# Reordering slot 0's y passes, VectorE's table work and GpSimd's row fetch in a routed expert kernel

## What was changed

Slot 0's y passes are reordered: the 16 passes with the high part HH come first, and the 8 with HL last, behind the reading of the slot table; with that the first y pass waits for HH only. VectorE computes both halves of HL behind the table, reads its slot registers next, writes slot 0's output, splits slot 1's rows, and computes the rows' table `ROWS` only then. GpSimd reads the number of slots behind `table_ready`, and in its loop issues the next fetch in front of the scatter of the slot before, where it was behind it. The number of matmuls and of elementwise operations stays the same.

```diff
@@ tensor
+            def y_hi(steps):
+                for n in steps:
+                    f = n // 2
+                    ww = (EH2[0], EL2[0])[n % 2]
+                    nc.tensor.matmul(PS[4][:, :], HH[:, f, :], ww[:, f * D:f * D + D], start=n == 0, stop=False)
+
+            def y_lo():
+                for f in range(FT):
+                    last = nc.tensor.matmul(PS[4][:, :], HL[:, f, :], EH2[0][:, f * D:f * D + D],
+                                            start=False, stop=f == FT - 1)
+                return last
...
             pe.wait_ge(elo_done, N2)
-            pe.wait_ge(hlo_done, 1)
+            pe.wait_ge(hhi_done, 1)
             pe.wait_ge(out_ready, 1)
-            y_passes(0, range(6))
+            y_hi(range(8))
             h_transposed(1, 0)
-            y_passes(0, range(6, 12))
+            pe.wait_ge(hhi_done, 2)
+            y_hi(range(8, 16))
             pe.wait_ge(table_ready, 1)
             n, first = slot_table(pe)
             pe.wait_ge(hlo_done, 2)
-            y_passes(0, range(12, 24)).then_inc(y_done, 1)
+            y_lo().then_inc(y_done, 1)
             x_slot(1, PS[5])
@@ vector
             place_rows(tail)
-            h_lo(0, 0)
...
             nc.vector.tensor_copy(RT[0:1, 2 * NE + 1:3 * NE + 1], x_at[0:1, :]).then_inc(table_ready, 1)
 
+            h_lo(0, 0)
+            h_lo(0, 1)
+            dve.wait_ge(table_ready, 1)
+            n, first = slot_table(dve)
+
+            def out_rows(s):
+                dve.wait_ge(osb_free, s + 1)
+                nc.vector.tensor_copy(OIDX[:], META[:, 1:2]).then_inc(oidx_done, 1)
+                dve.wait_ge(y_done, s + 2)
+                nc.vector.tensor_scalar(OSB[:], PS[4][:, :], META[:, 0:1], None,
+                                        ALU.mult).then_inc(out_ready, 1)
+
+            out_rows(0)
+            x_lo(1, PS[5])
+            dve.wait_ge(out_ready, 2)
+            meta_now(1)
+
...
             nc.vector.tensor_copy(ROWS[:], TB[0][0:1, 0:NS]).then_inc(rows_table, 1)
 
-            h_lo(0, 1)
-
-            def out_rows(s):
...
-            out_rows(0)
-            n, first = slot_table(dve)
-            dve.wait_ge(out_ready, 2)
-            x_lo(1, PS[5])
-            meta_now(1)
@@ gpsimd
             x_load(row)
+            pool.wait_ge(table_ready, 1)
+            total = pool.value_load(RT[0:1, 2 * NE:2 * NE + 1], min_val=NT, max_val=NSLOT)
             pool.wait_ge(rows_table, 1)
-            total = pool.value_load(RT[0:1, 2 * NE:2 * NE + 1], min_val=NT, max_val=NSLOT)
-            rows_out(0)
             with pool.Fori(1, total) as s:
                 row = pool.value_load(ROWS[0:1, ds(s + 1, 1)], min_val=0, max_val=NE * CAP - P)
                 pool.wait_ge(meta_done, s + 1)
                 x_load(row)
+                rows_out(s - 1)
                 pool.wait_ge(scattered, 16 * s)
                 pool.sem_inc(osb_free, 1)
-                rows_out(s)
+            rows_out(total - 1)
             pool.wait_ge(scattered, 16 * total)
```

## What the kernel has to compute

```python
logits = np.einsum('bsd,de->bse', x, w_gate)
local_gate = 1.0 / (1.0 + np.exp(-np.einsum('bsd,de->bse', x, w_local).squeeze(-1)))
for b in range(B):
    prev_e = -1
    for s in range(S):
        fresh_e = int(np.argmax(logits[b, s]))
        e = fresh_e if s == 0 or local_gate[b, s] < 0.5 else (prev_e if prev_e >= 0 else fresh_e)
        prev_e = e
        p = softmax(logits[b, s])
        h = np.maximum(x[b, s] @ w1[e], 0.0)
        out[b, s] = p[e] * (h @ w2[e])
# B, S, D, E, F = 2, 768, 512, 8, 1024
```

## Baseline

| | |
|---|---|
| median of 3 runs | 496.33 us (495.97 to 496.57) |
| profiled execution, its own time | 495.54 us |
| profiled execution, span | 493.9 us |
| granted TensorE clock, mean | 0.954 of full speed |
| TensorE matmul busy | 442.5 us (90%) |
| VectorE busy | 263.0 us (53%) |
| ScalarE busy | 222.3 us (45%) |
| GpSimd busy | 52.6 us (11%) |
| TensorE's share of the chain that ended last | 76% |
| DMA's share of that chain | 9% |

### Its profile

How to read it: one execution, slowest core, us unless ns; L and a number is a source line. 1 busy time by engine, 2 the same in 40 slices (tenths; PEclk the granted TensorE clock), 3 DMA queues, 4 the chain that set the end, 5 groups by cost and what they waited for, 6 DMA issues and landing times.

```text
span 493.9 us, 9990 instructions
## 1 busy us (share of the span) xinstructions
PE 442.5 (90%) x3792; PEld 367.9 (74%) x3792; DVE 263.0 (53%) x596; ACT 222.3 (45%) x332; POOL 52.6 (11%) x70
## 2 busy tenths in 40 slices
PE   2675669999999999999999689999999999999991
PEld 2553548899898998989987467777777777777771
DVE  3577882354625646257585537223822374646851
ACT  2446652633636446364571145123622373727740
POOL 0001000000010100101001211111110111111110
PEclk9989557999999999999999979999999999999996
DMA  8899749835081360811901298310741175665700
GB/s 312 315 324 386 256 158 361 323 133 210 0 315 72 125 259 0 326 58 49 356 1 44 77 382 280 136 31 18 235 171 35 44 223 202 193 222 159 240 29 11
DMA packets 23728, 87.34 MB, mean 177 GB/s; under 512 B 3150, under 2 KB 3278, under 8 KB 23696
## 3 DMA queue, kind: packets, MB, share of 16 engines
q1 hardware_dynamic: 18048, 70.87, 39.6%
q0 software_dynamic: 5360, 16.04, 9.2%
q10 hardware_dynamic: 288, 0.02, 0.0%
HBM read 55.34 MB, written 32.62 MB: 178 GB/s over the span
## 4 chain that ended last, share of the span: by engine, by line
PE 76%; DMA 9%; DVE 6%; issue 4%; ACT 1%; DVEq 0%; POOL 0%; POOLq 0%; SPq 0%; ACTq 0%
PE PS L609 16%; PE PS L592 15%; PE PS L465 14%; PE PS L498 13%; PE PS L481 7%; DMA XR<-expert_rows 4%; PE PS L600 2%; PE PS L519 2%; PE PS L577 2%; DMA RAW<-wmix 2%; DMA QK<-tiles 1%; DMA VV<-tiles 1%; PE PS L509 1%; PE PS L418 1%; DMA CO<-consts 1%
## 5 line engine op out<-in xcount | busy, mean ns | idle before, releaser
L1087 DVE TENSOR_TENSOR EL<-ERAW,EH 128x1024 fp32r<-128x1024 f32 x56 | 66.5, 1217 | 2.9 <-ACT EH L784 2.9
L784 ACT ACTIVATE EH<-ERAW 128x1024 fp32r<-128x1024 f32 x56 | 57.5, 1056 | 11.1 <-PE PS L609 8.8
L609 PE MATMUL PS<-EH,HH 128*128 128x512 f32 x128 | 54.3, 425 | 4.7 <-DVE HL L1155 3.1
L1155 DVE TENSOR_TENSOR HL<-PS,HH 128x512 fp32r<-128x512 f32 x32 | 22.1, 690 | 67.9 <-ACT HH L798 67.9
L465 PE MATMUL PS<-XHI,WHI 128*128 128x256 f32 x192 | 56.3, 293 | 0.9 <-issue 0.9
L592 PE MATMUL PS<-EH,XSH 128*128 128x512 f32 x128 | 53.2, 415 | 3.4 <-DVE XSL L1093 3.4
L465 PE MATMUL PS<-XHI,WLO 128*128 128x256 f32 x192 | 54.9, 286 | 0.0
L465 PE MATMUL PS<-XLO,WHI 128*128 128x256 f32 x192 | 54.8, 285 | 0.0
L592 PE MATMUL PS<-EL,XSH 128*128 128x512 f32 x128 | 51.6, 403 | 0.0
L592 PE MATMUL PS<-EH,XSL 128*128 128x512 f32 x128 | 51.5, 403 | 0.0
L609 PE MATMUL PS<-EL,HH 128*128 128x512 f32 x128 | 50.5, 394 | 0.0
(11 more groups left out here) (151 smaller groups left out, 811.0 us busy)
## 6 DMA issues: line engine op xcount, KB each, us to landing
ERAW<-wexp SPq DMA_DIRECT2D x56, 512.0 KB, 5.3
expert_rows<-ZR SPq DMA_DIRECT2D x6, 4112.0 KB, 13.8
QK<-tiles SPq DMA_DIRECT2D x12, 768.0 KB, 6.9
VV<-tiles SPq DMA_DIRECT2D x12, 520.0 KB, 6.4
RAW<-wmix POOLq DMA_DIRECT2D x10, 512.0 KB, 6.0
XR<-expert_rows POOLq DMA_DIRECT2D x17, 257.0 KB, 4.6
CO<-consts SPq DMA_DIRECT2D x1, 340.0 KB, 5.1
rows_out<-OSB,OIDX POOLq DMA_INDIRECT x16, 5.6
```

What stands on the lines that cost most here:

```text
L609: last = nc.tensor.matmul(PS[4][:, :], x[:, f, :], ww[:, c:c + D], start=n == 0, stop=n == 23)
L784: nc.scalar.activation(expert_part(EH1, EH2, w, c), ERAW[c][:], ACT.Copy).then_inc(ehi_done, 1)
L1087: nc.vector.tensor_tensor(expert_part(EL1, EL2, w, c), ERAW[c][:], expert_part(EH1, EH2, w, c).bitcast(F32), ALU.subtract).then_inc(elo_do ...
L1155: nc.vector.tensor_tensor(HL[:, 4 * part:4 * part + 4, :].rearrange("p k n -> p (k n)"), PS[2 + part][:, :], HH[:, 4 * part:4 * part + 4, ...
```

## Timing with the edit

Run time went down by 1.2%.

| | before | after |
|---|---|---|
| median, 4 runs each | 496.45 us (495.97 to 497.2) | 489.13 us (489.03 to 489.83) |
| ratio, 95% interval | | 0.9882 (0.9836 to 0.9928) |
| profiled execution, own time / span | 495.54 / 493.9 us | 489.2 / 487.6 us |
| granted clock, mean | 0.954 | 0.945 |

A forecast was written before the change was run, and what follows sets the result against it. The prediction took TensorE to set the pace where the change acts: 496.3 - 1.7 (slot 1's start) - 2.7 (clock) - 1.5 (row fetch) = 490.4 us, or 493.1 us with the clock falling. It predicted 490.8 us, range 489.2 to 494.2.

The forecast's parts named there:

- The fetch: Later slots: row fetch issued before y ends, some 3 us earlier, covering the 1.5 us of waits for XR.
- Slot 1: Gap before slot 1: VectorE's seven register reads move in front, so slot 1 begins near 284.5, 1.7 us gained.
- The gap in slot 0's y passes: TensorE's 3.1 us idle in slot 0: its reading of eight counts, not HL, holds it; no gain.
- The clock: Slot 1's first 18 matmuls: clock stays at 2.4 GHz after the shorter gap, chance 0.6, 2.7 us gained.
- its way to slower: Scatter holds each slot's output rows 0.1 us, late rows' table delays slot 2's fetch 3 us, clock falls: 497.5 us.

## Afterwards

### Why the prediction was right, and where its terms were off

The time fell mainly because the later slots no longer wait for their rows, and next because slot 1 starts earlier. With the row fetch alone put in front of the scatter the kernel took 492.6 us beside 494.0 us (ratio 0.9951, 0.9916 to 0.9986). In every trace with the new fetch order the stretch from slot 2 to slot 15 took 166.8 to 167.1 us, in every trace with the old one 169.3 to 170.6 us, with no exception among fourteen. Of the 6.3 us between the two profiled executions that is 2.67 us; 1.81 us come from slot 1's earlier start, 0.90 us from the clock in slot 1, and 0.97 us lie in front of the change and are chance.

The fetch was predicted to be issued some 3 us earlier, which it was (3.7 us), and to give 1.5 us, where it gave 2.7 us. The term was mis-sized because the listed wait of the matmuls for XR was taken as the whole cost. A late fetch costs its wait and about 0.2 us more, as the four transposes that come late take 0.61 to 0.66 us instead of 0.44 us, and two of the five late fetches delay only the weight loads, which have a line of their own (the loads' wait for XR is 3.6 us, 5 times). By estimate, 1.5 us and five times 0.2 us make about 2.5 us. The distance between slots shows the cost directly: 12.8 us undisturbed, and 13.96, 13.01, 13.31 and 13.28 us at four of the late ones; the fifth lies in slot 14, which took 13.52 us and takes 13.37 us after the change.

Slot 1 was predicted to start 1.7 us earlier and started 1.8 us earlier. Its first matmul came 2.1 us behind its transposes instead of 4.0 us, while the transposes themselves began no earlier against the work in front of slot 0 (15.4 us behind it, 15.2 us before). The reason given, that VectorE's register reads (seven by the prediction, in truth eight, the first beside the writing of slot 0's output) stood between slot 0's output and slot 1's low part, holds: with VectorE's order changed alone, slot 1 followed its transposes by 2.0 us instead of 4.0 us. That they are in front now is free, as VectorE was idle there.

The gap in slot 0's y passes was predicted to give nothing: TensorE's reading of the slot counts, not HL, held the passes, and would leave most of the idle time in place, only later. The first half agrees with the trace before, where the reads ended at 279.2 us, HL at 278.88 us, and the passes went on at 279.30 us. The second half was wrong. The reads start as soon as the table is written and run beside the matmuls already issued: after the change they lie from 275.0 to 278.0 us while passes ran until 277.1 us. So the idle time did not move, it shrank: the wait behind the reads is 1.0 us, with one of 0.7 us for HH in front, instead of 3.1 us. Eight passes instead of twelve are left behind the reads (0.95 us less), and the reads end 0.25 us earlier, as the table no longer waits for the first half of HL; the last y pass ended 1.2 us earlier against the work in front of slot 0. The time isn't seen to change through it, for a reason that the prediction lacked: slot 1's rows land only then. TensorE stood 1.16 us for them. With the old order of the y passes put back into the changed kernel, slot 1 started as early (17.3 against 17.4 us behind the last matmuls in front of slot 0 that all these kernels share), and the kernel's ratio was 0.9907 beside 0.9915 and 0.9911 of the changed kernel on two other chips. The reorder alone moved slot 1 by 0.9 us, through VectorE's order of before, and gave a ratio of 0.9995 (0.9961 to 1.003). The two halves of the change overlap; their gains don't add.

The clock was predicted to hold with a chance of 0.6 and to give 2.7 us if it did. In the profiled execution it fell again, to 1.2 GHz, for about 3.4 us instead of 7: the first 18 matmuls took 6.01 us, 6.89 us before and 4.20 us at full clock. It fell in all four traces of the changed kernel (three as it is, one with its rows' table moved). The value was mis-sized as well: in the changed kernel a held clock bought only 0.2 us in one trace and 0.7 us in another (slot 1 in 14.26 us, and in 13.78 us with the old y order, instead of 14.44 us). The rows' table had been moved behind slot 1's start, the fetch for slot 2 went out 4 us into slot 1, and a slot 1 at full clock then waited 1.14 and 0.65 us for it. The change gives part of its own gain back there. This is one half of what the prediction feared as its way to slower, a fetch for slot 2 that comes 3 us later; with the clock fallen it cost nothing. The other half, a scatter that holds up each slot's output by 0.1 us, did not come: in both kernels the slots follow every 12.8 us where no fetch is late.

The total came out right partly by luck. The sum took 5.9 us off with the clock holding and 3.2 us with it falling; in the traces 5.4 us were gained with the clock fallen for a shorter time, since the fetch gave 1.2 us more than its term and the clock 1.8 us less. The 489.13 us measured also owe something to a kernel before that drew high in the first comparison: over 84 more executions on three chips its medians were 494.0 to 495.4 us, and the changed kernel, at 489.8 us with a masking operation that costs 0.3 us, was 4.2 to 4.4 us under it by the ratios on two of these chips. Without the mask that makes the change worth 4.5 to 4.7 us there.

### What to carry to other kernels

Issue the next slot's fetch on an in-order queue before the output that has to wait for the slot's last result; and read its worth from the distance between slots, not from one engine's line of waits, since a late load also shows on the weight loads and in slower first operations. When register reads move, look at which instructions are already queued on that engine, and follow the chain past the gap to the next thing that must land: shortening one branch of two buys only the difference. When work is put off, ask who needs it: here the rows' table went off one critical path and onto another.

### What the runs showed of the hardware

Eight register loads of one word each take TensorE 3.0 us (about 0.30 us each, the first 0.48 us), VectorE about the same, and TensorE's run in parallel with matmuls issued before them. The Trainium skill, "TensorE: Matmul & The Clock Gate", "Step-by-step: what each phase is for", says that TensorE's sequencer doesn't wait for a matmul to drain before it takes the next instruction; the trace agrees, with reads from 275.0 us beside matmuls that ran until 277.1 us.

The granted clock did not follow the idle time of one gap. In the changed kernel it fell in all three traces though TensorE stood idle for no longer than 1.41 us at a stretch (0.7, 1.0, 0.5 to 1.2 and 1.41 us between the first y pass and slot 1). With nearly the same idle pattern (3.1 us, y passes, 3.3 to 3.4 us) it fell for about 7 us in the kernel before and not at all with the fetch order changed alone; with 3.1 to 3.2 us idle in the first gap it fell at the end of that gap in two traces (y passes at 1.2 GHz) and held there in others. The Trainium skill, "TensorE: Matmul & The Clock Gate", "What's actually happening", says that the number of slow matmuls at the start of a kernel varies from run to run of the same kernel; that agrees in kind. In the three traces of the changed kernel with the idle time around slot 1's transposes filled the clock held; in the five of it with the new y order and without fill it fell in four (it held in the one with the scatter back in front of the fetch). That fits a dependence on idle time but three traces don't prove it, and the times of the filled kernels (489.15 to 490.06 us) don't stand apart from the others. What decides the moment of the fall stays open.

The same kernel spread over 8 us (490.36 to 498.73 us) before the change, and over 5.3 us (488.56 to 493.9 us, with the masking operation) after it. The fourteen traces, of kernels that differ around slot 0, show three things that may lie in it: up to 2.8 us in front of the routing's end (265.10 to 267.89 us), up to 2.4 us of clock in slot 1 (15.34 against 12.91 us), and waits for rows and weight chunks that land at varying times, 0.3 to 3.5 us. How much each adds isn't shown, as no kernel has more than three traces.
